# Attention's output kept turned from attention to the mixer, both in one program, and the mixer's last 64 tokens stacked in one operand

### What is the reference?

```python
def _attn_ref(q, k, v):            # q, k, v: 4 batches, 8 heads, 1152 tokens, 64
    q_pool = q.reshape(B, H, S // 2, 2, D).mean(axis=3)
    scores = scale * np.matmul(q_pool, k.transpose(0, 1, 3, 2))
    attn = np.exp(scores - np.max(scores, axis=-1, keepdims=True))
    attn = attn / (np.sum(attn, axis=-1, keepdims=True) + 1e-09)
    return np.matmul(attn, v)

def _moe_ref(x, w_in, w_spatial, b_spatial, w_out):   # x: (4, 576, 512)
    h = np.maximum(x @ w_in, 0.0)                     # w_in: (512, 1024)
    u, v = (h[..., :d_ff // 2], h[..., d_ff // 2:])
    v_n = (v - mu) / np.sqrt(var + 1e-06)
    v_s = np.einsum('ts,bsd->btd', w_spatial, v_n) + b_spatial[None, :, None]
    return (u * v_s) @ w_out

def _moe2_ref(x, w_gate, w_local, w1, w2):            # 8 experts, F = 1024
    logits, local_gate = x @ w_gate, sigmoid(x @ w_local)
    # token by token: e = argmax(logits), or the expert of the token before
    # where local_gate >= 0.5 and it is not the first token of its batch
    h = np.maximum(x[b, s] @ w1[e], 0.0)
    out[b, s] = p[e] * (h @ w2[e])

x = attention output, heads side by side: (4, 576, 512)
return _moe2_ref(_moe_ref(x))
```

### Which lines change?

The output of attention stays turned. SyncE copies its lower 64 partitions to a tile `moved` on partitions 0 to 63, VectorE adds the two, and the sum is stored turned. The softmax sums of a pair are inverted by VectorE, turned by one transpose and stored apart. The mixer loads a turned x tile into one of two slots, with the inverses broadcast over 64 partitions beside it, and GpSimd multiplies them; ScalarE and VectorE split it from there, so that nothing is turned. Query rows are dealt to tiles in the order of tokens, so the load of q has four rows of 512 bytes for each partition in place of one of 2048. Attention and the mixer stand in one program block: `late` parts of the mixer (loads of the first x tiles, the low part of w_in, two tiles normalised and split) are issued in the last pair. In the mixing the last token tile holds its 64 tokens twice: the values' high part on partitions 0 to 63 and their low part on 64 to 127, against w_spatial's high part on both and its low part on the first 64 (the rest zero), which takes two products in place of three. The core of the diff:

```diff
-            def fold(g):
-                for i, n in enumerate(FOLDS[g]):
-                    mm = nc.tensor.transpose(misc[:, i * P:(i + 1) * P], out_t[:, n * P:(n + 1) * P], ident)
-                mm.then_inc(s["fold_done"], 1)
+        def turn_inverse(j):
+            pe.wait_ge(s["inverse_ready"], j + 1)
+            nc.tensor.transpose(misc[0:NT, 0:P], inverse[:], ident).then_inc(s["inverse_turned"], 1)

+        def move(j, side):                                   # SyncE
+            first, last = ((0, T), (T, 2 * T))[side]
+            sp.wait_ge(s["acc_evac"], 4 * j + 2 * side + 3)
+            sp.dma_start(moved[:, first:last], out_t[DH:P, first:last]
+                         ).then_inc(s["b_moved" if side else "a_moved"], 16)
+        def store_a(j):
+            sp.wait_ge(s["a_added"], j + 1)
+            sp.dma_start(x_dram[j, 0], out_t[0:DH, 0:T]).then_inc(s["a_stored"], 16)

+        def add_moved(j, side):                              # VectorE, at tiles 0 and 4
+            first, last = ((0, T), (T, 2 * T))[side]
+            dve.wait_ge(s["b_moved" if side else "a_moved"], 16 * (j + 1 + side))
+            nc.vector.tensor_tensor(out_t[0:DH, first:last], out_t[0:DH, first:last], moved[:, first:last],
+                                    ALU.add).then_inc(s["b_added" if side else "a_added"], 1)

-            def load_x(b):
-                for t in range(QT):
-                    rows = rows_of(t)
-                    sp.dma_start(x_in[0:rows, t], xd[b, t * P:t * P + rows]).then_inc(x_loaded[t], 16)
+        def load_x(b, t):
+            rows = rows_of(t)
+            if t >= 2 or not (isinstance(b, int) and b == 0):
+                sp.wait_ge(s["x_lo"], QT * b + max(t - 1, 0))
+            sp.dma_start(x_part(t, 0), xd[b, :, :, t * P:t * P + rows]).then_inc(x_loaded[t], 16)
+            for par in range(2):
+                first = (t + par * QT) * P if t < QT - 1 else t * P + par * REM
+                sp.dma_start(x_part(t, 1)[par * DH:(par + 1) * DH],
+                             inv_d[b, :, first:first + rows].unsqueeze(0).to_broadcast([DH, KD, rows])
+                             ).then_inc(x_loaded[t], 16)

-        def turn_x(b, t):
...
-            for k in range(KD):
-                mm = nc.tensor.transpose(x_bank(t)[:, k * P:(k + 1) * P], x_in[:, t, k, 1:P + 1], ident)
-            mm.then_inc(s["x_turned"], 1)

+        def late(n):                                         # GpSimd, last pair, tiles 5 to 8
+            if n == QT:
+                pool.wait_ge(att["win_hi"], KD)
+                pool.wait_ge(att["turned"], 3 * (9 * PAIRS - 9 + QT - 1))
+            k = n - QT
+            cols = slice(FH, DF)
+            nc.gpsimd.tensor_tensor(win_l[:, k, cols], win_raw[:, k, cols], win_h[:, k, cols].bitcast(F32),
+                                    ALU.subtract).then_inc(s["win_lo_v"], 1)
+            if n in (QT + 1, QT + 2):
+                normalise(0, n - QT - 1)

-        def halves(out, terms):
-            for half in range(2):
-                cols = slice(half * HT, (half + 1) * HT)
-                mm = three(out[:, half, 0:HT], [(a, (bh[:, cols], bl[:, cols])) for a, (bh, bl) in terms])
+        def weigh_tokens(out, cols):
+            last = QT - 1
+            for half in range(2):
+                tokens = slice(half * HT, (half + 1) * HT)
+                terms = [pair for t in range(last) for pair in (
+                    (val_h[:, t, cols], wsp_h[:, t, tokens]), (val_h[:, t, cols], wsp_l[:, t, tokens]),
+                    (val_l[:, t, cols], wsp_h[:, t, tokens]))]
+                terms += [(val_h[:, last, cols], wsp[:, last, tokens]) for wsp in (wsp_h, wsp_l)]
+                for i, (a, w) in enumerate(terms):
+                    mm = nc.tensor.matmul(out[:, half, 0:HT], a, w, start=(i == 0), stop=(i == len(terms) - 1))

+        def stack_values(b):                                 # ScalarE
+            act.wait_ge(s["val_lo"], b + 1)
+            nc.scalar.copy(val_h[REM:P, QT - 1], val_l[REM:P, QT - 1].bitcast(F32)).then_inc(s["val_stacked"], 1)
```

More of the change, by code:

```diff
@@ L98, in shape_constants, with attention @@
     return c
-FOLDS = ((0, 1), (2, 3), (4, 5, 6), (7, 8))
-def attention(nc, ctx, q, k, v, x_dram, shape_consts, consts, consts_loaded, w_in, stage, win_h,
+def attention(nc, ctx, whole, q, k, v, x_dram, inv_dram, shape_consts, consts, consts_loaded, w_in, stage, win_h,
               sorted_dram, filled):
@@ L143, in attention @@
     out_t = sb("out_t", [P, NT * P])
+    moved = sb("moved", [DH, NT * P])
     neg_max = sb("neg_max", [P, 3])
     row_sum = sb("row_sum", [P, NT])
-    x_pair = sb("x_pair", [P, QT - 1, XW])
-    x_rest = sb("x_rest", [P, DH + 2])
+    sums = sb("sums", [P, NT])
+    inverse = sb("inverse", [P, NT])
+    inverse_t = sb("inverse_t", [NT, P])
     pad_row = sb("pad_row", [P, ROW])
@@ L214, in extra @@
             return None
[L215 to L220, removed]
-            return None
-        pair = j - 1 if n < AHEAD else j
-        return job + (None, pair, "fold_evac", 4 * pair + job[1] + 1)
+        if n >= AHEAD and not after:
+            return None
+        pair = j + 1 if n >= AHEAD else j
+        return job + (pair, "prep_evac", prep_number(pair, *job[1:]) + 1)
     def extra_before(j, n, slot, before, after):
@@ L737, in mixer_and_routing, with sync_program, load_kq, load_v @@
-def mixer_and_routing(nc, ctx, x_dram, consts, stage, shared, w_spatial, b_spatial, w_out,
+    def sync_program(sp, late):
+        def load_kq(par, head):
+            sp.dma_start(k_nat[par][:], k_d[head]).then_inc(k_loaded[par], 16)
+            src = q_d[head]
+            sp.dma_start(
+                q_nat[par][:, par:par + SHARED],
+                src[0:2 * MAIN].rearrange("(t p r) d -> p t r d", t=SHARED, r=2),
+            ).then_inc(q_loaded[par], 16)
+            if par == 1:
+                for i in range(2):
+                    sp.dma_start(
+                        q_nat[1][i * REM:(i + 1) * REM, 0],
+                        q_d[head - 1 + i][2 * MAIN:].rearrange("(p r) d -> p r d", r=2)
+                    ).then_inc(q_loaded[1], 16)
+        def load_v(par, head):
+            sp.dma_start(v_nat[par][:], v_d[head]).then_inc(v_loaded[par], 16)
+        def move(j, side):
[6 more added lines that the diff above has]
+            sp.dma_start(x_dram[j, 0], out_t[0:DH, 0:T]).then_inc(s["a_stored"], 16)
+        def store_b(j):
+            sp.wait_ge(s["b_added"], j + 2)
+            sp.dma_start(x_dram[j, 1, :, MAIN:T], out_t[0:DH, T:T + REM]).then_inc(s["b_stored"], 16)
+            sp.dma_start(x_dram[j, 1, :, 0:MAIN], out_t[0:DH, T + REM:2 * T]).then_inc(s["b_stored"], 16)
+        def store_inverse(j):
+            sp.wait_ge(s["inverse_evac"], j + 1)
+            sp.dma_start(inv_dram[j], inverse_t[:]).then_inc(s["inverse_stored"], 16)
+        for par in range(2):
+            load_kq(par, par)
+            if par == 0:
+                sp.dma_start(consts[:], shape_consts).then_inc(consts_loaded, 16)
+        for par in range(2):
+            load_v(par, par)
+        sp.dma_start(stage[:].rearrange("p (k n) -> p k n", k=KD), w_in.rearrange("(k p) n -> p k n", p=P)
+                     ).then_inc(s["win_loaded"], 16)
+        for stored in ("a_stored", "b_stored", "inverse_stored"):
+            sp.sem_inc(s[stored], 1)
+        for par in range(2):
+            sp.wait_ge(s["split_done"], par + 1)
+            load_kq(par, 2 + par)
+        sp.wait_ge(s["v_split"], 1)
+        load_v(0, 2)
+        def pair(j, before, two_after, after):
+            if before:
+                store_a(j - 1)
+            if two_after:
+                sp.wait_ge(s["split_done"], 2 * j + 3)
+                load_kq(0, 2 * j + 4)
+            if before:
+                move(j - 1, 1)
+                store_inverse(j - 1)
+            if after:
+                sp.wait_ge(s["v_split"], 2 * j + 2)
+                load_v(1, 2 * j + 3)
+            if before:
+                store_b(j - 1)
+            if two_after:
+                sp.wait_ge(s["split_done"], 2 * j + 4)
+                load_kq(1, 2 * j + 5)
+            if not after:
+                late(0)
+            move(j, 0)
+            if two_after:
+                sp.wait_ge(s["v_split"], 2 * j + 3)
+                load_v(0, 2 * j + 4)
+        pair(0, False, True, True)
+        with sp.Fori(1, PAIRS - 2) as j:
+            pair(j, True, True, True)
+        pair(PAIRS - 2, True, False, True)
+        pair(PAIRS - 1, True, False, False)
+        move(PAIRS - 1, 1)
+        late(1)
+        store_a(PAIRS - 1)
+        store_inverse(PAIRS - 1)
+        store_b(PAIRS - 1)
+        late(2)
@@ new lines, in pool_program, with high, low, split_k @@
+    def pool_program(pool, late):
+        pool.sem_inc(s["mid_split"], 3)
+        nc.gpsimd.memset(pad_row[:, 0:DM + 1], 0.0).then_inc(s["pad_step"], 1)
```

(157 more changed lines are left out.)

905 lines of the change are left out of this document (375 added, 530 removed).

### What did one profiled run look like?

How to read it: one execution, slowest core, us unless ns; L and a number is a source line. 1 busy time by engine, 2 the same in 40 slices (tenths; PEclk the granted TensorE clock), 3 DMA queues, 4 the chain that set the end, 5 groups by cost and what they waited for, 6 DMA issues and landing times.

```text
span 1160.3 us, 23393 instructions
## 1 busy us (share of the span) xinstructions
PE 1083.1 (93%) x7145; PEld 993.7 (86%) x7146; DVE 714.6 (62%) x1269; ACT 595.7 (51%) x1168; POOL 574.2 (49%) x733
## 2 busy tenths in 40 slices
PE   6999999999999999999599999999939999899997
PEld 5999999999999999999489998989827787687875
DVE  3888888888888888888444272735626532733422
ACT  4777787777777777777152323324304322623211
POOL 5888888888988888887321030210213301411210
PEclk9999999999999999999799999999959999999999
DMA  6445543345554334433330104020237412530110
GB/s 200 143 154 162 151 129 123 109 146 152 162 162 140 119 105 132 152 121 102 90 97 1 42 19 136 0 78 2 77 139 271 156 36 67 210 125 28 36 46 23
DMA packets 68160, 126.06 MB, mean 109 GB/s; under 512 B 8286, under 2 KB 19678, under 8 KB 68128
## 3 DMA queue, kind: packets, MB, share of 16 engines
q1 hardware_dynamic: 38768, 53.13, 14.9%
q10 hardware_dynamic: 23376, 52.59, 14.4%
q0 software_dynamic: 5984, 19.95, 4.8%
HBM read 69.29 MB, written 57.40 MB: 109 GB/s over the span
## 4 chain that ended last, share of the span: by engine, by line
PE 40%; DVE 4%; DMA 2%; issue 2%; DVEq 1%; ACT 1%; POOL 1%; SPq 0%; POOLq 0%; ACTq 0%
PE second_ps L1715 10%; PE wide L958 8%; PE first_ps L1707 8%; PE tall L958 5%; PE tall L1027 3%; PE smalls L1027 3%; PE ht_ps L1699 1%; PE xt_ps L1692 1%; DVEq L1581 1%; DMA x_and_u<-moe_w 1%; DMA w_raw<-moe_w 1%; PE smalls L1098 1%; PE smalls L949 0%; DMA x_and_u<-x_heads 0%; DVE val L1420 0%
## 5 line engine op out<-in xcount | busy, mean ns | idle before, releaser
L674 DVE TENSOR_SCALAR_CACHE_REDUCE probs<-scores 128x1152 f32<-128x1152 f32 x144 | 195.3, 1356 | 80.0 <-PE scores L496 80.0
L496 PE MATMUL scores<-k_t,q_t 128*128 128x384 f32 x960 | 197.4, 343 | 3.6 <-DVE q_t L679 1.9
L503 PE MATMUL ring<-consts,probs 128*128 128x128 f32 x1296 | 181.1, 273 | 1.2 <-DVE pt_l L726 1.2
L605 ACT ACTIVATE probs<-probs,neg_max 128x1152 f32<-128x1152 f32 x144 | 180.8, 1256 | 0.4 <-DVE probs L674 0.3
L643 ACT CAST pt_h<-ring 128x384 fp32r<-128x384 f32 x288 | 138.7, 482 | 79.3 <-PE ring L503 76.0
L521 PE MATMUL acc<-pt_h,v_parts 128*128 128x256 f32 (+1 forms) x576 | 171.1, 319 | 4.6 <-POOL pt_l L347 4.1
L496 PEld LDWEIGHTS scores<-k_t,q_t 128*128 128x128 f32 x960 | 163.5, 190 | 5.2 <-issue 2.3
L521 PE MATMUL acc<-pt_l,v_parts 128*128 128x256 f32 (+1 forms) x576 | 157.5, 295 | 0.0
L503 PEld LDWEIGHTS ring<-consts,probs 128*128 128x128 f32 x1296 | 150.6, 141 | 6.9 <-issue 3.2
L347 POOL TENSOR_TENSOR pt_l<-mid,pt_h 128x384 fp32r<-128x384 f32 x144 | 145.7, 1012 | 12.0
L726 DVE TENSOR_TENSOR pt_l<-ring,pt_h 128x384 fp32r<-128x384 f32 x288 | 145.6, 547 | 0.0
(11 more groups left out here) (241 smaller groups left out, 2444.2 us busy)
## 6 DMA issues: line engine op xcount, KB each, us to landing
sorted_tokens<-pad_row ACTq DMA_DIRECT2D x16, 2570.0 KB, 11.4
x_and_u<-moe_w POOLq DMA_DIRECT2D x10, 1024.0 KB, 7.3
k_nat<-k SPq DMA_DIRECT2D x32, 288.0 KB, 2.8
v_nat<-v SPq DMA_DIRECT2D x32, 288.0 KB, 4.5
q_nat<-q SPq DMA_DIRECT2D x32, 256.0 KB, 3.0
w_raw<-moe_w ACTq DMA_DIRECT2D x3, 2048.0 KB, 9.4
rows_in<-sorted_tokens SPq DMA_DIRECT2D x23, 257.0 KB, 2.7
x_heads<-x_pair SPq DMA_DIRECT2D x16, 260.0 KB, 2.3
```

The source lines that it names most:

```text
L496: mm = nc.tensor.matmul(scores[:, c, 0:CK], q_t[:, side, n + par], k_t[par][:, c * CK:(c + 1) * CK], start=(i == 0), stop=(i == len(terms) ...
L503: mm = nc.tensor.transpose(ring[c][:, i * P:(i + 1) * P], probs[n % 3][:, c, i * P:(i + 1) * P], ident)
L605: nc.scalar.activation(probs[n % 3][:], probs[n % 3][:], ACT.Exp, bias=neg_max[:, n % 3:n % 3 + 1], scale=-1.0, accum_out=row_sum[:, n:n + ...
L674: nc.vector.tensor_scalar(probs[n % 3][:], scores[:, :, 0:CK], -0.5 * DH ** -0.5, None, ALU.mult, ALU.min, accum_out=neg_max[:, n % 3:n % ...
```

### How fast was the old version?

| | |
|---|---|
| median of 3 runs | 1164.11 us (1160.85 to 1164.44) |
| the profiled execution's own time | 1161.99 us |
| its span | 1160.3 us |
| mean granted clock of TensorE | 0.978 |
| TensorE busy | 1083.1 us (93%) |
| VectorE busy | 714.6 us (62%) |
| ScalarE busy | 595.7 us (51%) |
| GpSimd busy | 574.2 us (49%) |

### What happened to the run time?

Run time stayed within half a per cent, down by 0.29%.

Over 20 runs each the changed kernel took 1158.85 us (median, 1157.03 to 1168.38) against 1163.38 us before: a ratio of 0.9971, with a 95% interval from 0.9959 to 0.9983. It is faster, by 4.5 us and not by the 38 us that were forecast. The profiled execution took 1157.71 us, with a span of 1156.1 us.

What follows compares the result with a forecast made beforehand. TensorE was taken to bound the kernel wherever the change touches. From 1164.1 us, savings of 48.5 us were taken and 10.5 us added back, giving 1126 us, between 1110 and 1144 us 8 times in 10.

Steps and rivals of the forecast that it cites:

- allowance of 10.5 us: Set against the savings: x tiles 2 to 4 passing two slots, GpSimd's splitting of w_in, VectorE's adding waiting for a copy.
- the seam: Between the attention and mixer programs: nearly all of 15.9 us of TensorE waiting, idling and half-speed clock should go.
- the mixing: In the mixer, 80 transposes of x taken out, 10.7 us, and one product of 15 in 32 halves, 4.7 us.
- The transposes in attention: In 16 pairs, nine folding transposes out against one new transpose of inverse sums: net 128, 17.2 us.
- The rival that was named: DMA move holds VectorE's queue and softmax, 2 us a pair, and x tiles come late: 60 us, 1176; slower 0.05.
- The other half: In the mixer, x tiles loaded with broadcast inverses in short rows come late by some 7 us in each of four batches.

### Why was the prediction wrong?

The direction was right: the kernel got faster. The size was wrong, 4.5 us in place of 38. Before its allowance of 10.5 us the forecast took out 48.5 us, and the profiled executions are 4.2 us apart. Of the 44.3 us between them, 28.4 are missing in attention, 12.6 at the seam and 3.2 in the mixing. The step that failed is this one: TensorE was taken to stay the limit of attention, and the part of its work that moved to VectorE was weighed as a wait for a DMA, and never as an instruction that competes with GpSimd. Between 155 and 270 us TensorE was idle 4.6 us where it had been idle 0.8.

- **The main cause.** The two halves of attention's output used to be added by reductions of 0.42 us that read PSUM. Now they are added by instructions of 64x576 elements with both sources in SBUF. Such an instruction and GpSimd's hold each other up: in attention it took 744 to 2045 ns by what GpSimd was doing at its start. GpSimd's two splits of k rose from 675 to 925 and from 1425 to 1536 ns, and one of v from 1440 to 1602 ns. VectorE's split of the probabilities stands behind the add in its program, and TensorE waited for it 16.6 us in attention where it had waited 0.2. With one source of the add put into PSUM, and its size, place and waits kept, the kernel took 1136.35 us; with both in SBUF at the same place 1162.4 us. Both runs store x without the low part of v, and differ only in where that source lies. The 26.1 us between them, 23.0 of them in attention, are what this cause costs.
- **The transposes in attention.** The forecast took them out at 0.134 us each, 17.2 us in all. The last score product started 11.2 us later instead, a miss of 28.4 us. With one source in PSUM it started 11.7 us earlier than before, so the waiting is 22.9 us of the miss. The other 5.5 us are mostly price. The 0.134 us was the mean of all TensorE instructions in a stretch, products of 128x384 among them, and a 128x128 transpose takes 0.11 us among its neighbours: 0.88 us for the eight of a pair. With one source in PSUM a pair took 32.74 us against 33.59 before, which is 0.85 us of these 0.88. So nearly all of the saving is real once VectorE doesn't hold it back.
- **The allowance.** 10.5 us were set aside for the seam, GpSimd's added work and the adds together. The adds alone took more than twice that, and the seam by itself used it up.
- **The rival that was named.** The forecast's way to a slower kernel had VectorE held about 2 us a pair by the adds, waiting for their copy by DMA. The size was near: a pair took 34.11 us, 1.4 us longer than with one source in PSUM. The mechanism was wrong: in the whole trace VectorE waited once for the copy, 1.6 us, in the tail. The other half, late x tiles in each of four batches, didn't come: from the first spatial product to the last, which takes in the three later batches, the run became 9.5 us shorter.
- **The seam.** Here 15.9 us were to go, and with the 20 transposes of the first batch's x 18.6 us. From the last score product to the first spatial product 6.0 us went, 12.6 us less. The gap from the last score product to the first v product shrank by 12.1 us, from 27.6 to 15.5. In what is left of it TensorE waited 2.9 us for GpSimd, which had parts of w_in and x tiles queued ahead of the last split of the probabilities. Behind it 6.1 us came back: TensorE waited 2.2 us for the third x tile, and 3.0 us for VectorE's clearing of small tiles, which now stands behind the statistics of v in its queue, where it had waited 0.5 us before; and the granted clock, back at 1.00 from 580 us before, averaged 0.83 from 580 to 600 us. What each of these is worth by itself was not tried.
- **The mixing.** For the three later batches the forecast had 60 x 0.134 = 8.0 us of x transposes and 4.7 us of products; the stretch of the spatial products shrank by 9.5 us. With the third product put back over 128 rows it was 205.8 us in place of 203.6, so the stacking gave 2.2 of its 4.7 us: its products were worth 4.3 us, at 0.133 us each, and TensorE waited 2.1 us more ahead of the spatial products, where it now waits for ScalarE's stacking copy. The transposes at 0.11 us are 6.6 us, which with the 2.2 makes 8.8 of the 9.5 us.

The Trainium skill states the mechanism. "SBUF — State Buffer", section "Who interferes with whom", says that a VectorE instruction with two SBUF inputs contends with a GpSimd instruction that reads SBUF, that one with at most one SBUF input outside the two-port modes does not, and that whoever comes first holds the shared access for its whole instruction. For the adds the traces agree in all three: 744 to 2049 ns with two SBUF sources, 685 to 743 ns with one in PSUM, 1.44 us for an add of 8 columns beside a 1.43 us instruction of GpSimd, and, where the add of 576 columns came first, 0.74 us for the add and 2.04 us for GpSimd's split in place of 1.44.

### What carries over to other kernels?

When work moves between engines, look at where the operands of its new form lie, and not only at its element count. Here GpSimd was 86% busy, and a sum of two SBUF tiles on VectorE took its own time plus what was left of GpSimd's instruction. Cutting it from 576 columns to 8 brought the kernel from 1158.85 to 1142.25 us and left the waiting; one source in PSUM took the waiting away (1136.35 us). Both of these runs leave the low part of v out of x, so they price the waiting; a kernel that keeps the low part and reads it from PSUM was not tried. In a loop where engines hand tiles round in order, a delay in front of the tile that TensorE needs can cancel more than was taken from TensorE: here 1.4 us a pair against 0.85. Price an instruction by what one more of its own shape takes among its neighbours, not by the mean of all shapes. An experiment that undoes a part should change one thing: three products over 64 rows in place of two over 128 differed in the number of products and in their rows, and priced neither.

### What did the runs show of the hardware that was not expected?

- An add of 64x8 elements on VectorE took 155 ns at least and 1458 ns at most, by what GpSimd was doing: the long ones end with the GpSimd instruction that was running when they started.
- Instructions with a single SBUF source can wait too. VectorE's small adds of 1e-9 to four sums, SBUF to SBUF, averaged 316 ns in the changed kernel, where those to five averaged 168 ns. In the run with one source of the large add in PSUM they averaged 934 ns, and each ended with the GpSimd instruction that it had started beside. Why four sums wait and five don't was not tried. Lines of that run, VectorE and then GpSimd:

```profile
202.90 0.94 DVE L699 TENSOR_SCALAR sums<-row_sum 128x4 f32<-128x4 f32 x1
```

```profile
202.79 1.02 POOL L361 TENSOR_TENSOR pt_l<-mid,pt_h 128x384 fp32r<-128x384 f32 x1
```

- Products over 64 rows between products over 128 rows cost: the first of them averaged 403 ns against 291 to 293 ns for those behind it, and the 32 groups cost 8.6 us in all against the same products over 128 rows. The Trainium skill, "TensorEngine Tiling (Array Packing)", section "Key Properties", states that a change of tiling mode drains TensorE. That fits the longer first product, but the trace doesn't show a drain as such.
- The granted clock averaged 0.64 from 565 to 570 us, 0.67 from 570 to 575 us and 0.83 from 580 to 600 us, although TensorE's longest wait there was 3.0 us; before, around a wait of 12.3 us, it had stood at 0.50 from 560 to 575 us. The means mix the two levels, 1.2 and 2.4 GHz: products of 128x512 start 0.43 us apart at 571.23 and 571.66 us, and 0.23 us apart at 573.80 and 574.03 us.
